# Second network: y of the first group fetched two expert tiles sooner, its first products ordered by blocks of x, late weights staged elsewhere

### Which function is being tuned?

```python
# 1: retention over 8 batches x 8 heads, 576 positions, head_dim 64
scores = scale * np.matmul(q, k.transpose(0, 1, 3, 2))
ret = scores * Dmat[None, :, :, :]          # causal decay gamma_h ** (i - j)
attn = np.matmul(ret, v)                    # -> x: 4608 tokens x 512
# 2: routed network, 8 experts, one expert per token, d_ff 1024
e_idx = np.argmax(x @ w_gate + modality_bias[modality_id], axis=1)
h = np.maximum(x[mask] @ w1[e], 0.0)
y[mask] = gate_w[mask, None] * (h @ w2[e])
# 3: dense "second network", d_ff 2048
h = np.maximum(y @ w_in, 0.0)
out = h * h @ w_out
```

### What does the change do?

`y_in` of group 0 is loaded when all expert tiles but the last two are stored, if the smaller first token of these two (`low_token`, a new VectorE operation for each tile) is at least 512. Its transposes go through four PSUM banks, one for each B block, in the order of the token tiles. The rounding and the low parts of group 0 are made by block over both halves of k (512 elements in one operation) instead of by half, with the operations on sums of the first pair of products between them, and PE multiplies each block as soon as it is there; `A11·B11` of the first two pairs is done before the rest. The late weights are staged at 144, 174 and 192 KiB, away from `y_in`, so y of group 1 is loaded right after the first two `w_out` blocks. The table has one more entry (`T_PREV`).

```diff
-        start = (nc.sbuf_base + 63) // 64 * 64
+        start = (nc.sbuf_base + 511) // 512 * 512
...
-        stage_late = at("stage_late", 176, [P, 2, 2, KD, P])
+        late_a = at("late_a", 144, [P, 2, KD, P])
+        late_b = [at(f"late_b{h}", kib, [P, KD, P]) for h, kib in enumerate((174, 192))]
...
-        XT_FIRST, XT_NEXT = (bank[6:8], bank[0:2]), PXY
+        XT_FIRST, XT_NEXT = bank[0:4], PXY
...
+        def late_stage(c):
+
+            return (late_b[0][:], late_b[1][:]) if (c - EARLY) % 2 == 0 else (late_a[:, 0], late_a[:, 1])
+
+        FIRST_H = [X_B11, X_B21, X_T2, X_T3, X_T1, X_B22, X_T4]
+        FIRST_L = [X_B11, X_T2, X_T3, X_T1, X_B21, X_B22, X_T4]
...
-            wait_y(last)
+            sp.wait_ge(w_up_l, 3 * EARLY)
+            sp.wait_ge(low_ready, last)
+            sp.sem_inc(sp_passed, 1)
+            low = sp.value_load(low_token[0:1, 0:1], min_val=0, max_val=TOKENS - 1)
+            wait_y(sp.value_load(table[0:1, T_PREV:T_PREV + 1], min_val=SURE - 2, max_val=SLOTS - 3))
+            with sp.If(low >= GROUP):
+                load_y(0)
             for ready in (w1_h_ready, w1_l_ready, w2_h_ready, w2_l_ready):
                 sp.wait_ge(ready, PIECES * active)
                 sp.sem_inc(sp_passed, 1)
-            sp.wait_ge(meta_ready, count)
-            sp.sem_inc(sp_passed, 1)
-            sp.wait_ge(w_up_l, 3 * EARLY)
-            last_u = (last - last // 2 * 2).with_bounds(min_val=0, max_val=1)
-            token = sp.value_load(meta[0:1, bass.ds(last_u, 1), 0:1].bitcast(I32), min_val=0, max_val=TOKENS - 1)
-            with sp.If(token >= GROUP):
-                load_y(0)
+            load_stage(EARLY)
             wait_y(count)
-            with sp.If(token < GROUP):
+            with sp.If(low < GROUP):
...
-                if c < EARLY + 2:
-                    sp.wait_ge(x2_transposed, KH)
+                if c == EARLY + 1:
+                    sp.wait_ge(xs_l_ready, len(FIRST_L))
                 else:
                     sp.wait_ge(w_up_l, 3 * (c - 1))
                 load_stage(c)
@@ -491,15 +500,12 @@
                 for i in range(KF2):
                     load_wout(KF2 * g + i)
                     if i == 1 and g == 0:
-                        load_late(EARLY)
+                        load_y(1)
                         load_late(EARLY + 1)
                     if i == 1 and g > 0:
                         store_out(g - 1)
                     if g == 0 and i in (6, 8, 10):
                         load_late(EARLY + i // 2 - 1)
-                    if g == 0 and i == 14:
-                        sp.wait_ge(w_up_l, 3 * FPAIRS)
-                        load_y(1)
                     if 0 < g < GROUPS - 1 and i == 4:
...
+            def first_high(x):
+                b = {X_B11: 0, X_B21: 1, X_B22: 3}
+                if x == X_B11:
+                    act.wait_ge(x2_transposed, 1)
+                elif x == X_B22:
+
+                    act.wait_ge(t_step, 3)
+                elif x != X_B21:
+                    act.wait_ge(t_step, {X_T1: 1, X_T2: 2, X_T3: 3, X_T4: 4}[x])
+                source = (XT_FIRST[b[x]][:].rearrange("p (m i) -> p m i", m=KH) if x in b else t_raw[:, :, x - X_T1])
+                act.activation(xs[:, 0, x], source, ACT.Copy).then_inc(xs_h_ready, 1)
+
+            def first_b12():
+                act.wait_ge(x2_transposed, KH)
+                act.activation(t_raw[:, :, 2], XT_FIRST[2][:].rearrange("p (m i) -> p m i", m=KH), ACT.Copy).then_inc(b12_ready, 1)
+
+            first_high(X_B11)
+            first_b12()
+            for x in FIRST_H[1:]:
+                first_high(x)
...
+            def find_low(t):
+
+                dve.wait_ge(meta_ready, t + 1)
+                dve.tensor_tensor(low_token[:], meta[:, 0, 0:1].bitcast(I32), meta[:, 1, 0:1].bitcast(I32), ALU.min)\
+                   .then_inc(low_ready, 1)
...
-            for m in range(KH):
-                x_mix(0, m)
-            for m, part in xs_order(0):
-                xs_low(0, m, part)
+            b11, b21, b12, b22 = (ps[:].rearrange("p (m i) -> p m i", m=KH) for ps in XT_FIRST)
+            t1, t2, t3, t4 = (t_raw[:, :, i] for i in range(4))
+
+            def first_low(x):
+                dve.wait_ge(xs_h_ready, FIRST_H.index(x) + 1)
+                source = {X_B11: b11, X_B21: b21, X_B22: b22, X_T1: t1, X_T2: t2, X_T3: t3, X_T4: t4}[x]
+                dve.tensor_tensor(xs[:, 1, x], source, xs[:, 0, x], ALU.subtract).then_inc(xs_l_ready, 1)
+
+            first_low(X_B11)
+            dve.wait_ge(b12_ready, 1)
+            dve.tensor_tensor(t1, t3, b11, ALU.subtract).then_inc(t_step, 1)
+            dve.wait_ge(t_step, 1)
+            dve.tensor_tensor(t2, b22, t1, ALU.subtract).then_inc(t_step, 1)
+            dve.tensor_tensor(t3, b22, t3, ALU.subtract).then_inc(t_step, 1)
+            first_low(X_T2)
+            first_low(X_T3)
+            first_low(X_T1)
+            first_sum(0)
+            first_low(X_B21)
+            dve.wait_ge(xs_h_ready, FIRST_H.index(X_B21) + 1)
+            dve.wait_ge(t_step, 2)
+            dve.tensor_tensor(t4, t2, b21, ALU.subtract).then_inc(t_step, 1)
+            first_low(X_B22)
+            second_sums(0)
+            first_low(X_T4)
             wout_low(0)
             for g in range(GROUPS):
                 q = FPAIRS * g
-                first_sum(q)
-                second_sums(q)
+                if g > 0:
+                    first_sum(q)
+                    second_sums(q)
                 if g > 0:
                     for j in (1, 3):
...
+            def up_b11(g, c):
                 q = FPAIRS * g + c
-                px, py = PXY[q % 2]
+                px = PXY[q % 2][0]
                 if c == 0:
-                    xs_ready(g, 0)
+                    xs_ready(g, X_B11)
                 if g == 0:
                     pe.wait_ge(w_up_h, 3 * (c + 1))
                     pe.wait_ge(w_up_l, 3 * (c + 1))
@@ -1592,21 +1648,35 @@
                     pe.wait_ge(relu_step, 2 * (q - 2) + 1)
                     pe.wait_ge(c_mixed, q - 1)
                 product(c, W_A11, X_B11, px[:, 0:HALF], True)
...
+            def up_first(g, c):
+                q = FPAIRS * g + c
+                px, py = PXY[q % 2]
+                if q >= 2:
+                    up_b11(g, c)
                 if c == 0:
-                    xs_ready(g, 1)
+                    xs_ready(g, X_T2)
                 product(c, W_S2, X_T2, px[:, HALF:GROUP], False).then_inc(x_first, 1)
+                if c == 0:
+                    xs_ready(g, X_T3)
                 product(c, W_S3, X_T3, py[:, 0:HALF], True)
+                if c == 0:
+                    xs_ready(g, X_T1)
                 product(c, W_S1, X_T1, py[:, HALF:GROUP], False).then_inc(y_first, 1)
                 if c == 0:
-                    xs_ready(g, 2)
+                    xs_ready(g, X_B21)
                 pe.wait_ge(u2_ready, q + 1)
                 product(c, W_A12, X_B21, px[:, 0:HALF], False).then_inc(x_full, 1)
...
-            for m in range(KH):
-                transpose_x2(0, m)
+            for j in range(4):
+                pe.wait_ge(y_loaded[j], 16)
+                for k in range(KD):
+                    b, at0 = j // 2 * 2 + k // KH, k % KH * HALF + j % 2 * P
+                    ins = nc.tensor.transpose(XT_FIRST[b][:, at0:at0 + P], y_in[:, j, k * P:(k + 1) * P], ident[:])
+                if j % 2 == 1:
+                    ins.then_inc(x2_transposed, 1)
+            up_b11(0, 0)
+            up_b11(0, 1)
             for g in range(GROUPS):
                 up_first(g, 0)
                 up_last(g, 0)

```

More of the change, by code:

```diff
@@ L55 @@
 T_ROW, T_SEEN, T_N, T_A, T_LAST = 0, SLOTS, 2 * SLOTS, 2 * SLOTS + 1, 2 * SLOTS + 2
-T_SWAP, T_EID = T_LAST + 1, T_LAST + 1 + SLOTS
+T_PREV = T_LAST + 1
+T_SWAP, T_EID = T_PREV + 1, T_PREV + 1 + SLOTS
 T_END = T_EID + EXPERTS
@@ L161, in routed_network @@
         meta = sb("meta", [P, 2, 8])
+        low_token = sb("low_token", [P, 1], I32)
         first_f = sb("first_f", [P, 1])
@@ L208, in routed_network @@
         x_in = at("x_in", 57, [P, 2, ROW])
-        xt_h = at("xt_h", 134.1875, [P, KD, P], F32R)
-        xt_l = at("xt_l", 136.1875, [P, KD, P], F32R)
+        xt_h = at("xt_h", 135, [P, KD, P], F32R)
+        xt_l = at("xt_l", 137, [P, KD, P], F32R)
         hid = at("hid", 42, [P, FF])
-        hidt_h = at("hidt_h", 138.1875, [P, KF, P], F32R)
+        hidt_h = at("hidt_h", 139, [P, KF, P], F32R)
         hidt_l = at("hidt_l", 46, [P, KF, P], F32R)
@@ L283, in routed_network @@
         hidt_l_ready = [sem(f"hidt_l_ready{j}") for j in range(2)]
-        y_done, y_ready, meta_ready = sem("y_done"), sem("y_ready"), sem("meta_ready")
+        y_done, y_ready, meta_ready, low_ready = sem("y_done"), sem("y_ready"), sem("meta_ready"), sem("low_ready")
         y_stored = [sem(f"y_stored{u}") for u in range(2)]
@@ L292, in routed_network @@
         y_loaded = [sem(f"y_loaded{j}") for j in range(4)]
```

(77 more changed lines are left out.)

### Where does the old version spend its time?

One profiled execution on the slowest core, in us unless ns is written; L12 is line 12 of the kernel. 1 busy time (PEld: TensorE's weight loads), 2 busy tenths in 40 slices (PEclk: granted clock), 3 DMA queues, 4 the chain that ended last, 5 costly groups with the idle time before them and its releaser, 6 DMA issues.

```text
span 1494.3 us, 28359 instructions
## 1 busy us (share of the span) xinstructions
PE 1455.6 (97%) x9921; PEld 1269.3 (85%) x9922; DVE 830.2 (56%) x1872; ACT 546.7 (37%) x1067; POOL 121.3 (8%) x139
## 2 busy tenths in 40 slices
PE   7999998999999999997999999999999999999999
PEld 6888876888888888886979999899898989989898
DVE  5667775722225222224777575665757566575754
ACT  4545552411113111111544343443434343343433
POOL 3333321100000000000000000000000000000000
PEclk9999999999999999998999999999999999999999
DMA  9999836511111111113223122131312213131211
GB/s 182 222 225 225 181 94 233 186 43 43 42 44 43 44 44 43 42 36 99 71 94 99 50 72 79 49 106 53 103 50 71 85 50 106 50 100 57 71 51 63
DMA packets 169773, 134.61 MB, mean 90 GB/s; under 512 B 119132, under 2 KB 127488, under 8 KB 169664
## 3 DMA queue, kind: packets, MB, share of 16 engines
q1 hardware_dynamic: 160848, 105.33, 26.6%
q0 software_dynamic: 7952, 27.68, 5.2%
q10 hardware_dynamic: 864, 0.14, 0.1%
HBM read 102.26 MB, written 30.85 MB: 89 GB/s over the span
## 4 chain that ended last, share of the span: by engine, by line
PE 92%; DVE 4%; DMA 1%; issue 1%; SPq 1%; ACT 0%; POOL 0%; POOLq 0%; DVEq 0%
PE bank L1335 85%; PE bank L1524 2%; PE bank L1353 1%; PE bank L1361 1%; PE bank L1495 1%; PE bank L1385 1%; PE bank L1568 1%; DMA y_in<-y_rows 1%; DVE onehot L925 1%; DVE logits L913 0%; DVE chosen L923 0%; DVE top L916 0%; DVE neg_max L918 0%; DVE first L920 0%; DMA x_sorted<-x_row,place_i 0%
## 5 line engine op out<-in xcount | busy, mean ns | idle before, releaser
L1335 PEld LDWEIGHTS bank<-xs,w_up 128*128 128x128 f32 x3024 | 383.8, 193 | 20.1 <-DVE sq L1239 4.2
L1335 PE MATMUL bank<-xs,w_up 128*128 128x256 f32 x3024 | 391.3, 285 | 7.5 <-ACT xs L769 3.5
L1335 PE MATMUL bank<-wout_h,sq_h 128*128 128x512 f32 x576 | 226.3, 393 | 0.0
L1335 PE MATMUL bank<-wout_l,sq_h 128*128 128x512 f32 x576 | 225.6, 392 | 0.0
L1335 PE MATMUL bank<-wout_h,sq_l 128*128 128x512 f32 x576 | 224.3, 389 | 0.0
L1243 DVE TENSOR_TENSOR sq_l<-sq,sq_h 128x512 fp32r<-128x512 f32 x144 | 99.6, 691 | 128.3 <-ACT sq_h L793 127.1
L793 ACT ACTIVATE sq_h<-sq 128x512 fp32r<-128x512 f32 x144 | 91.0, 632 | 137.0 <-DVE sq L1255 134.7
L1186 DVE TENSOR_TENSOR wout_l<-wout_raw,wout_h 128x512 fp32r<-128x512 f32 x144 | 99.4, 690 | 72.7 <-ACT wout_h L760 72.1
L1335 PEld LDWEIGHTS bank<-wout_h,sq_l 128*128 128x128 f32 x576 | 108.2, 188 | 23.4
L1335 PEld LDWEIGHTS bank<-wout_h,sq_h 128*128 128x128 f32 x576 | 108.7, 189 | 18.8
L1335 PEld LDWEIGHTS bank<-wout_l,sq_h 128*128 128x128 f32 x576 | 108.7, 189 | 17.5
(11 more groups left out here) (193 smaller groups left out, 2009.3 us busy)
## 6 DMA issues: line engine op xcount, KB each, us to landing
wout_raw<-in_moe_w_out SPq DMA_DIRECT2D x144, 256.0 KB, 2.6
x_in<-x_sorted SPq DMA_DIRECT2D x37, 260.0 KB, 2.7
y_in<-y_rows SPq DMA_DIRECT2D x36, 256.0 KB, 4.1
out<-y_in SPq DMA_DIRECT2D x36, 256.0 KB, 2.3
qkv<-in_k SPq DMA_DIRECT2D x32, 256.0 KB, 4.2
qkv<-in_q SPq DMA_DIRECT2D x32, 256.0 KB, 5.1
qkv<-in_v SPq DMA_DIRECT2D x32, 256.0 KB, 5.2
w_raw<-in_moe_w POOLq DMA_DIRECT2D x4, 2048.0 KB, 11.8
```

Source lines behind the costliest of these rows:

```text
L1335: return nc.tensor.matmul(*args, skip_group_check=True, **kw)
```

### How fast was the old version?

| what | value |
|---|---|
| median of 3 runs | 1496.22 us (1494.79 to 1496.48) |
| the profiled execution: its time | 1496.07 us |
| the profiled execution: its span | 1494.3 us |
| PE busy | 1455.6 us, 97% |
| PEld / DVE / ACT busy | 85% / 56% / 37% |
| chain that ended last, share of PE | 92% |
| PE waiting in `transpose_x2` (L1568) for `y_in`, 676 to 830 us | 6.5 us, 8 times |
| PE waiting in 676 to 830 us for ACT `xs` (L769) and DVE `xs` (L1213) | 3.5 us and 1.3 us |
| twelve matmuls of 256 columns at the full clock (from 773.31 us) | 1.59 us |
| VectorE takes y of the last two expert tiles out of PSUM at | 684.68 and 693.18 us |
| mean granted TensorE clock | 0.992 |

### What was predicted before the run?

The prediction took the kernel as bound by PE, 97% busy: 1496.2 less 5.5 (first gap) less 5.4 (second gap) plus 0.1 (additions) gives 1485.4 us, range 1482.5 to 1489.5.

### Did it help?

Change in run time: -0.94%.

| | before | after |
|---|---|---|
| median (lowest to highest), 4 runs each | 1496.35 us (1494.79 to 1498.21) | 1482.17 us (1480.03 to 1483.80) |
| ratio to before, 95% interval | | 0.9906 (0.989 to 0.9923) |
| the profiled execution: time, span | 1496.07, 1494.3 us | 1480.03, 1478.4 us |
| mean granted clock | 0.992 | 0.997 |
| PE busy | 1455.6 us (97%) | 1444.8 us (98%) |

The profiled execution of after is the fastest of its four, so the traces differ by 15.9 us of span.

A forecast was written before the change was run, and what follows sets the result against it.

The forecast's parts named there:

- first gap: From the experts' last matmul to the first of `down`: y sooner starts `down` at 711 instead of 716.6, 5.5 us.
- The change can act only on two gaps of PE.: Whole kernel: PE is 97% busy, so only the second network's start and group 1's first transposes can gain.
- The shorter gaps should bring the clock back sooner, not at once.: Start of the second network: clock stood at 0.50; the last 36 matmuls take 4.8 us at full clock, twice that at half.
- With y fetched two tiles sooner it is there.: End of the experts: y fetched two tiles, about 8.5 us each, sooner is there at 693.1; transposes done near 695.6.
- Second gap: First transposes of group 1: they end near 779, saving 3.9 us, plus some 1.5 us of clock; together 5.4 us.
- The additions to the other engines: One tiny VectorE operation per expert tile and one more table entry fall on engines that wait for PE: about 0.1 us.
- The way to a slower kernel: Late pairs: y of group 1 competes with late weights, PE waits about 3 us in each of five: 1500 us; slower 0.02.

### Why was the prediction right in its direction and too small?

The kernel went from 1496.35 to 1482.17 us, 14.2 us less, where 10.8 were forecast. The main cause is the start of the second network: from the end of the last expert matmul to the first matmul of `down` it took 23.48 us before and 15.28 us after, 8.2 us less. PE stood still for 3.9 us there instead of 7.9, and needed 11.38 us instead of 15.61 for the same 16 transposes and 12 products of six matmuls, at a granted clock of 1.00 instead of 0.71. The second cause is the early load of y of group 1, 5.4 us; the third is the new memory layout, 2.2 us in the expert tiles. Together they are 15.8 of the 15.9 us between the two profiled spans; the medians differ by 14.2 us, since the profiled execution after was its fastest.

Two steps failed, both to the same side: a third place was put at nothing (2.2 us), and the first gap's term was too small (2.7 us). With either of them right, and the range moved along, the measured time would have been inside it.

- **"The change can act only on two gaps of PE."** This step failed. The sum had one term for the gap at the start of the second network and one for the wait at the transposes of group 1, and none for the expert tiles, where PE is busy without a pause. But these follow each other every 12.301 us instead of 12.373, and 31 periods make 2.2 us. With the start of the tiles on 64 bytes and the three operands `xt_h`, `xt_l` and `hidt_h` at their old offsets again, all else changed, the period was 12.372 us. The new start stands in the diff, and the three offsets are part of the same change; the sum gave them nothing. The change moved where operands lie, and PE's matmuls of 512 columns became shorter (403 to 401 ns and 405 to 402 ns on average for two of the forms). Why, no run shows.
- **First gap: 5.5 us forecast, 8.2 measured.** VectorE was to pace PE until the last sum of y's blocks, T4, was ready, with six products left; that is what the trace shows, so the mechanism was right and the term was mis-sized by 2.7 us. The way to T4 was put at 11.9 us after the last expert matmul (705 less 693.1) and took 10.5 (700.89 less 690.38): the 16 transposes were done after 1.8 us instead of 2.5, and VectorE began its first operation on them before the last was through (691.92 against 692.13 us). And the last six products with what follows were put at 6 us, for a clock that is low for part of them, and took 4.8.
- **"The shorter gaps should bring the clock back sooner, not at once."** Wrong for the profiled execution: it never fell. Before, 0.71 was granted on average over the gap, after it was 1.00. The clock's share is shown by itself: in the kernel before, with matmuls nobody reads put into the pauses, the clock stayed at 1.00 and the gap went from 23.48 to 21.54 us. Two parts of the change keep it up: with the old order of the products and y early, the clock fell to 0.50 during a pause of 4.8 us and the gap was 19.78 us; with y loaded as before and the new order, the clock was 0.83 on average and the gap 20.08 us. Either part undone costs 4.5 or 4.8 us; that is 9.3 us together, more than the 8.2 of both at once. The surplus lies in PE's busy time, 2.3 and 3.2 us more than after for the one part and the other, against 4.2 for both; the idle time adds up (2.2 and 1.6 us against 4.0). That fits a clock that can be lost only once. The Trainium skill, page "TensorE: Matmul & The Clock Gate", section "What's actually happening", names two levels, 1.2 and 2.4 GHz, and none between. The trace agrees, with 0.50 and 1.00 and averages of the two where a window spans a change.
- **"With y fetched two tiles sooner it is there."** The outcome holds, the reason only in part. The condition moved by one tile, not by two: before, y was loaded once all tiles but the last were stored, and after once all but the last two were. In the traces the load goes out 2.6 us ahead of the end of the last expert matmul before (690.52 to 693.08 us) and 11.0 us after (679.35 to 690.38). And what it waits for last is no longer a store: the queue waits 19.2 us for `low_token`, the smaller first token of the last two tiles, which VectorE has at 677.6 us. With the condition put back by one tile and nothing else, PE did not wait for y, and the kernel took 1483.34 us; but the last expert tile of the profiled execution was itself slowed by 1.6 us, and without that PE would have waited for about 1.4 us (an estimate from the landing of y's four parts). The place in the queue helps, too: the load now stands ahead of four waits for the split expert weights, and in that run it went out 3.15 us after the scatter that it waits for, instead of the 4.29 us of the kernel before. With condition and place both as before, PE waited three times for y, and the kernel took 1486.19 us, 1481.98 to 1487.66.
- **Second gap: 5.4 us forecast, 5.4 measured.** 153.16 us became 147.79 from the first matmul of `down` to the transposes of group 2. With this load alone put back to its late place, the staging of the weights left as it is after, the kernel took 1488.45 us, 6.3 us more than after, and the stretch 153.86 us. The sum, a wait of 3.9 us and 1.5 us for the clock, was right for this pair of traces.
- **The additions to the other engines, 0.1 us.** The small VectorE operation takes 0.16 us in each expert tile and hides: the tiles became shorter with it.
- **The way to a slower kernel**, in which y of group 1 competes with the late weights and PE waits about 3 us in each of five pairs, did not occur: with both on the queue together, PE was busy 146.92 of 147.79 us of the stretch.

### What carries over to other kernels?

A pause of PE can cost twice, as idle time and as half the clock after it; read both from the windows behind it. Here short pieces of useful work put into the pauses, with the data there in time, gave back both. A buffer that is shared only to save memory makes a load wait for work that it does not need: look at what a late transfer's queue waits for, in order, before giving it more lead. When a diff moves addresses, compare the period of a loop that it leaves alone.

### What did the runs show of the hardware that was not expected?

- The place of operands in memory changed the pace of a PE that was busy all the time: 12.372 or 12.373 us a tile in three traces (start on 64 bytes), 12.299 to 12.301 in five (start on 512 bytes, offsets in whole KiB).
- The clock does not fall every time at the same pause. Every kernel has a pause of 1.8 to 1.9 us in the last expert tile, for `hidt_l`. In two of eight traces the granted clock fell around it (0.72 and 0.78 over the 6 to 8 us there), and the stretch from the transposes of `hid` in the last tile but one to the last expert matmul was 22.04 us instead of 20.4 to 20.6. With PE's program and its waits in the first gap the same as after (3.0 and 0.8 us), the run with y one tile later still lost 1.2 us to the clock there, where after lost nothing.
